# Two-block local attention ahead of two FFNs: masked scores of both key blocks merged by a minimum before the exp

## The edit

Within the window of 128 a query sees key c of its own block or key c of the block before, never both. The two masked 128-column score blocks of a step are therefore merged by an elementwise minimum (scores are negated, masked ones are huge), on VectorE, once for two steps. A step then has one exp over 132 columns in place of 260 and one transpose a head in place of two. The merged probabilities are multiplied with the values of the block before; for the own block's part GpSimd multiplies the transposed probabilities with a 0/1 triangle (`causal`), and TensorE multiplies the product with the differences of the values of neighbouring blocks (`value_steps`, GpSimd, once for each sequence and pair of heads). Block 1 now takes the sinks as a part of their own, as later blocks did. All transposes of a group fill one bank and are copied at once, by ScalarE, which also takes all copies of the sides; the lags grow by a group and the ring of probabilities from 6 to 12 steps. Left out below: buffers, semaphores, `probs_at` (a view of one head's columns), the set-up of masks and triangle, first loads, and some turns of the splitting that moved by a group.

```diff
+    segs, starts = [[(0, P, 0)]], [sinks]
+    columns = list(range(sinks)) + list(range(P))
+    for block in range(1, n_blocks):
+        before, own = ((block - 1) * P, P), (block * P, P)
+        if block % 2:
+            segs.append([(*before, sinks), (*own, P + sinks), (0, sinks, 0)])
+            starts.append(len(columns) - P - sinks)
+            columns += list(range(block * P, (block + 1) * P))
         else:
-            segs.append([((block - 1) * P, P, sinks), (block * P, P, P + sinks), (0, sinks, 0)])
-            starts.append(at[block - 1] - sinks)
-        if block and block % 2:
-            if block > 1:
-                columns += list(range((block - 1) * P, block * P))
-            at[block] = len(columns)
-            columns += list(range(block * P, (block + 1) * P))
-        elif block:
-            columns += list(range(block * P, (block + 1) * P)) + list(range(sinks))
-            at[block] = len(columns)
-        else:
-            columns += list(range(P))
+            segs.append([(*before, 0), (*own, P), (0, sinks, 2 * P)])
+            starts.append(len(columns) - P)
+            columns += list(range(block * P, (block + 1) * P)) + list(range(sinks)) + list(range(block * P, (block + 1) * P))
     return segs, starts, columns
...
+    PROBS_RING = 12
+
+    MASK_OF = [i if i < 4 else 2 + i % 2 for i in range(NB)]
+    MASK_AT = range(min(NB, 4))
+    MERGED_AT = [0 if i == 0 else SINKS if i % 2 else P for i in range(NB)]
+    EXP_AT = [0 if i % 2 else MERGED_AT[i] for i in range(NB)]
+    EXP_WIDTH = [P + (SINKS if i else 0) for i in range(NB)]
 
     BODY = BATCH * NB
     ALL_STEPS = HEAD_PAIRS * BODY
-    FIRST = 2 * P
-
-    T_LAG, D_LAG, S_LAG, V_LAG, X_LAG = 2, 2, 4, 4, 6
+    FIRST_KEYS = KEY_START[1] + WIDTH[1]
+
+    E_LAG, T_LAG, D_LAG, S_LAG, V_LAG, X_LAG = 2, 4, 4, 6, 6, 8
...
+        def both_steps(k, first, odd_first):
+            at, apart = ring(k) * WMAX * 2, WMAX + odd_first - first
+            return probs[:, at + 2 * first:at + 2 * first + 4 * apart].rearrange("p (k w) -> p k w", k=2)[:, :, 0:2 * P]
...
+            def own_part(it, k):
+                g, first = groups(it, k), 0 if BLOCK(k) else 2
+                pool.wait_ge(T_copied, g + 1)
+                if g == 0:
+                    pool.wait_ge(causal_ready, 1)
+                if due(g - 1):
+                    pool.wait_ge(out_ready, g - 1)
+                pool.sem_inc(own_begun, 1)
+                pool.tensor_tensor(own_probs_T[:, group_slot(k), first:4, :], probs_T[:, group_slot(k), first:4, :],
+                                   causal[:, :].unsqueeze(1).to_broadcast([P, 4 - first, P]), ALU.mult).then_inc(own_made, 1)
+
+            def step_values(it, s):
+                if s % NB == 1:
+                    b = s // NB
+                    pool.wait_ge(v_loaded[b], 48 * it + 48)
+                    pool.tensor_tensor(value_steps[b][:, :, :], values[b][:, 1:NB, :], values[b][:, 0:NB - 1, :], ALU.subtract
+                                       ).then_inc(steps_made, 1)
...
-            def exps(it, k, h):
-                act.wait_ge(masked, 2 * steps(it, k) + h + 1)
-                tile = probs[:, ring(k), 0:WIDTH[BLOCK(k)], h]
-                act.activation(tile, tile, ACT.Exp, bias=neg_max[:, ring(k), h:h + 1], scale=-1.0,
-                               accum_out=total[:, ring(k), h:h + 1]).then_inc(exps_ready, 1)
+            def exps(it, k):
+                act.wait_ge(merged, groups(it, k) + 1)
+                for h in range(2):
+                    tile = probs_at(k, h, EXP_AT[BLOCK(k)], EXP_WIDTH[BLOCK(k)])
+                    act.activation(tile, tile, ACT.Exp, bias=neg_max[:, ring(k), h:h + 1], scale=-1.0,
+                                   accum_out=total[:, ring(k), h:h + 1]).then_inc(exps_ready, 1)
 
             def transposed_to_sbuf(it, k):
-                n = len(WHOLE[BLOCK(k)]) * P
-                act.wait_ge(transposed, steps(it, k) + 1)
-                if due(groups(it, k) - 1):
-                    act.wait_ge(out_ready, groups(it, k) - 1)
-                act.activation(probs_T[:, k % 4, :, 0:n], transposed_at(k, n), ACT.Copy).then_inc(T_copied[0], 1)
+                g = groups(it, k)
+                act.wait_ge(transposed, g + 1)
+                if due(g - 1):
+                    act.wait_ge(out_ready, g - 1)
+                act.activation(probs_T[:, group_slot(k), :, :].rearrange("p c q -> p (c q)"), psum[:, 4 + group_slot(k), :], ACT.Copy
+                               ).then_inc(T_copied, 1)
 
             def sides_to_sbuf(it, k):
-                if group_slot(k) == 0:
-                    return
                 g = groups(it, k)
                 act.wait_ge(sides_ready, g + 1)
                 if due(g - 1):
                     act.wait_ge(x_copied, g - 1)
-                at = 0 if CUT[BLOCK(k)] else P
-                act.activation(sides[:, 1, at:3 * P], sides_at(at, 3 * P), ACT.Copy).then_inc(sides_copied[1], 1)
+                act.activation(sides[:, group_slot(k), :], sides_at(0, 3 * P), ACT.Copy).then_inc(sides_copied, 1)
...
+            unrolled([once_a_group(E_LAG, exps), once_a_group(S_LAG, sides_to_sbuf),
+                      once_a_group(E_LAG, lambda it, k: exps(it, k + 1)), once_a_group(T_LAG, transposed_to_sbuf)], first_splits)
...
-            def transposed_to_sbuf(it, k):
-                n = len(WHOLE[BLOCK(k)]) * P
-                dve.wait_ge(transposed, steps(it, k) + 1)
-                if due(groups(it, k) - 1):
-                    dve.wait_ge(out_ready, groups(it, k) - 1)
-                dve.tensor_copy(probs_T[:, k % 4, :, 0:n], transposed_at(k, n)).then_inc(T_copied[1], 1)
-
-            def sides_to_sbuf(it, k):
-                if group_slot(k):
-                    return
-                g = groups(it, k)
-                dve.wait_ge(sides_ready, g + 1)
-                if due(g - 1):
-                    dve.wait_ge(x_copied, g - 1)
-                at = 0 if CUT[BLOCK(k)] else P
-                dve.tensor_copy(sides[:, 0, at:3 * P], sides_at(at, 3 * P)).then_inc(sides_copied[0], 1)
+            def merge(it, k):
+                i = BLOCK(k)
+                dve.wait_ge(masked, 4 * groups(it, k) + 4)
+                if i:
+                    dve.tensor_tensor(both_steps(k, MERGED_AT[i], MERGED_AT[i + 1]), both_steps(k, 0, SINKS),
+                                      both_steps(k, P, P + SINKS), ALU.min).then_inc(merged, 1)
...
             def transposes(it, k):
-                if isinstance(it, int) and steps(it, k) == 0:
+                g = groups(it, k)
+                if isinstance(it, int) and g == 0:
                     pe.wait_ge(masks_ready, 1)
-                if due(groups(it, k)):
-                    pe.wait_ge(T_copied[k % 2], groups(it, k))
-                for h in range(2):
-                    pe.wait_ge(exps_ready, 2 * steps(it, k) + h + 1)
-                    for j, (_, _, column) in enumerate(WHOLE[BLOCK(k)]):
-                        last = pe.transpose(transposed_at(k, 2 * P)[:, h, j * P:(j + 1) * P],
-                                            probs[:, ring(k), column:column + P, h], identity[:, :])
+                if due(g - 1):
+                    pe.wait_ge(T_copied, g - 1)
+                for j in (k, k + 1):
+                    for h in range(2):
+                        pe.wait_ge(exps_ready, 4 * g + 2 * (j - k) + h + 1)
+                        last = pe.transpose(transposed_at(k, 2 * (j - k) + h), probs_at(j, h, MERGED_AT[BLOCK(j)], P), identity[:, :])
                 last.then_inc(transposed, 1)
 
             def side_transposes(it, k):
                 g = groups(it, k)
                 if isinstance(it, int) and g == 0:
-                    pe.wait_ge(sides_cleared, 1)
+                    pe.wait_ge(sides_cleared, 3)
                 pe.wait_ge(widened, g + 1)
                 if due(g):
-                    pe.wait_ge(sides_copied[1 - group_slot(k)], it * (BODY // 4) + (k - 2) // 4 + 1)
-                if CUT[BLOCK(k)]:
-                    pe.transpose(psum[0:4 * SINKS, 7, 0:P], both_sink_probs(k), identity[:, :])
+                    pe.wait_ge(sides_copied, g)
+                pe.transpose(psum[0:4 * SINKS, 7, 0:P], both_sink_probs(k), identity[:, :])
                 for j in range(2):
                     last = pe.transpose(sides_at((1 + j) * P, (2 + j) * P), inverse[:, group_slot(k), j, :], identity[:, :])
                 last.then_inc(sides_ready, 1)
 
             def values_product(it, k):
                 b, g, slot = PAIR(k), groups(it, k), group_slot(k)
-                if k % 2 == 0:
-                    pe.wait_ge(sides_copied[slot], it * (BODY // 4) + k // 4 + 1)
-                    if due(g):
-                        pe.wait_ge(x_copied, g)
-                pe.wait_ge(T_copied[k % 2], g + 1)
-                i = BLOCK(k)
-                if i == 0:
+                pe.wait_ge(sides_copied, g + 1)
+                if due(g):
```

(79 more changed lines are left out.)

85 lines of the change are left out of this document (37 added, 48 removed).

## What the kernel has to compute

```python
scale = 1.0 / np.sqrt(D)                      # B=2, H=8, S=768, D=64
scores = scale * np.matmul(q, k.transpose(0, 1, 3, 2))
keep = (pos[None, :] < 4) | ((rel >= 0) & (rel < 128))   # rel = query - key
scores = np.where(keep, scores, -1000000000.0)
a = np.exp(scores - np.max(scores, axis=-1, keepdims=True))
a = a / (np.sum(a, axis=-1, keepdims=True) + 1e-09)
x = np.matmul(a, v)                           # heads side by side: 1536 x 512
h = x @ w_in;  x = (h * np.clip(h + 3.0, 0.0, 6.0) / 6.0) @ w_out     # 512 -> 2048 -> 512
h = x @ w_in2; y = (h * (1.0 / (1.0 + np.exp(-1.702 * h)))) @ w_out2
```

## Where the time went without the edit

| | before |
|---|---|
| median of 3 runs | 607.16 us (606.81 to 607.42) |
| the profiled execution | 607.62 us, span 605.8 us |
| TensorE (PE) busy | 595.0 us (98%) |
| VectorE (DVE) busy | 410.4 us (68%) |
| ScalarE (ACT) busy | 273.0 us (45%) |
| GpSimd (POOL) busy | 168.3 us (28%) |
| chain that ended last | PE 88%, DVE 5%, issue 3%, ACT 2% |

### One profiled run, no edit

One profiled execution on the slowest core, in us unless ns is written; L12 is line 12 of the kernel. 1 busy time (PEld: TensorE's weight loads), 2 busy tenths in 40 slices (PEclk: granted clock), 3 DMA queues, 4 the chain that ended last, 5 costly groups with the idle time before them and its releaser, 6 DMA issues.

```text
span 605.8 us, 11129 instructions
## 1 busy us (share of the span) xinstructions
PE 595.0 (98%) x4080; PEld 528.6 (87%) x4080; DVE 410.4 (68%) x812; ACT 273.0 (45%) x587; POOL 168.3 (28%) x180
## 2 busy tenths in 40 slices
PE   6999999999999999999999999999999999999997
PEld 4878779888898999989898999989898999989896
DVE  4778996679997354665546987799755457554543
ACT  5778774546464232442324755456323225222322
POOL 3145341888920000000000797894000000000000
PEclk9999999999999999999999999999999999999999
DMA  5725282577885445453634558778647445465501
GB/s 191 273 90 175 88 304 70 189 256 262 306 344 196 170 155 209 137 228 121 221 142 156 190 207 299 261 266 319 219 153 248 186 150 216 134 217 203 211 31 70
DMA packets 16280, 119.09 MB, mean 197 GB/s; under 512 B 1904, under 2 KB 2288, under 8 KB 10096
## 3 DMA queue, kind: packets, MB, share of 16 engines
q1 hardware_dynamic: 16240, 118.60, 54.4%
HBM read 86.08 MB, written 32.51 MB: 196 GB/s over the span
## 4 chain that ended last, share of the span: by engine, by line
PE 88%; DVE 5%; issue 3%; ACT 2%; POOL 1%; DMA 1%; SPq 0%; DVEq 0%; ACTq 0%
PE psum L1020 12%; PE psum L1022 12%; PE psum L1021 12%; PE psum L1062 7%; PE psum L1063 7%; PE psum L1064 7%; PE psum L1058 6%; PE psum L1057 6%; PE psum L1059 6%; PE psum L950 4%; PE psum L990 3%; PE psum L961 3%; DVE gated L896 1%; PE psum L995 1%; POOL up_split L541 1%
## 5 line engine op out<-in xcount | busy, mean ns | idle before, releaser
L1020 PE MATMUL psum<-x_split,up_split 128*128 128x256 f32 x672 | 190.9, 284 | 0.5 <-POOL up_split L541 0.4
L1022 PE MATMUL psum<-x_split,up_split 128*128 128x256 f32 x672 | 190.1, 283 | 0.0
L1021 PE MATMUL psum<-x_split,up_split 128*128 128x256 f32 x672 | 190.1, 283 | 0.0
L1020 PEld LDWEIGHTS psum<-x_split,up_split 128*128 128x128 f32 x672 | 128.7, 192 | 4.9 <-POOL up_split L541 2.8
L1021 PEld LDWEIGHTS psum<-x_split,up_split 128*128 128x128 f32 x672 | 128.8, 192 | 1.6
L1022 PEld LDWEIGHTS psum<-x_split,up_split 128*128 128x128 f32 x672 | 128.8, 192 | 0.0
L541 POOL TENSOR_TENSOR up_split<-up_raw,up_split 128x512 fp32r<-128x512 f32 (+1 forms) x32 | 38.6, 1225 | 190.2 <-ACT up_split L628 190.2
L878 DVE TENSOR_TENSOR hidden<-psum,hidden 128x512 f32<-128x512 f32 x48 | 33.0, 687 | 77.7 <-PE psum L1022 77.7
L690 ACT ACTIVATE gated<-hidden,one_half 128x512 f32<-128x512 f32 x48 | 32.4, 716 | 100.3 <-DVE hidden L889 100.3
L1057 PE MATMUL psum<-gated_split,down_split 128*128 128x512 f32 x192 | 75.0, 391 | 0.0
L1062 PE MATMUL psum<-down_split,gated_split 128*128 128x512 f32 x192 | 75.0, 391 | 0.0
(11 more groups left out here) (77 smaller groups left out, 899.7 us busy)
## 6 DMA issues: line engine op xcount, KB each, us to landing
up_split<-kept_up SPq DMA_DIRECT2D x32, 1792.0 KB, 7.3
kept_up<-up_split SPq DMA_DIRECT2D x16, 1792.0 KB, 6.6
up_raw<-w SPq DMA_DIRECT2D x16, 512.0 KB, 8.5
down_raw<-w SPq DMA_DIRECT2D x16, 512.0 KB, 9.3
raw<-qk SPq DMA_DIRECT2D x7, 900.0 KB, 4.6
values<-v_keys SPq DMA_DIRECT2D x8, 384.0 KB
out<-y_stage SPq DMA_DIRECT2D x12, 256.0 KB, 8.5
raw<-qk SPq DMA_DIRECT2D x1, 388.0 KB, 3.9
```

Of the source, the lines that this page charges most:

```text
L1020: pe.matmul(product_at(q), w_high, x_high, start=d == 0, stop=False)
L1021: pe.matmul(product_at(q), w_high, x_low, start=False, stop=False)
L1022: last = pe.matmul(product_at(q), w_low, x_high, start=False, stop=d == 1)
```

## Expected

TensorE bounds the attention, then GpSimd becomes the limit and takes back most of 7 us; gains of 1.8 and 1.8 us less about 1.5 for the drain sum to -2 us: 605.0 us, range 599 to 611.

## Timing with the edit

The kernel now needs 2.2% more time.

| | before | changed |
|---|---|---|
| median | 606.98 us (606.47 to 607.42, 4 runs) | 620.67 us (618.51 to 621.5, 4 runs) |
| profiled execution, span | 607.62 us, 605.8 us | 618.51 us, 616.7 us |
| PE, DVE, ACT, POOL busy | 595.0, 410.4, 273.0, 168.3 us | 592.2, 414.4, 270.8, 213.5 us |

The ratio is 1.0222, 95% interval 1.0208 to 1.0235. TensorE has 40 matmul records fewer (4040 for 4080), as meant, and the kernel takes 13.7 us more.

What follows compares the result with a forecast made beforehand.

Steps and rivals of the forecast that it cites:

- TensorE limits the attention, and loses 7 us of work: Attention: TensorE 19.77 of 20 us busy; fewer transposes net 0.9 us for three groups, 7 us for all 24.
- The first six groups, without weights on GpSimd, keep 0.3 us each, the other 18 gain 0.1 each: Attention's 24 groups: first six gain 0.3 us each, 1.8 us; other 18 perhaps 0.1 each, 1.8 us.
- GpSimd works 3.5 to 3.8 us a group and becomes the limit, at the old pace of a group: GpSimd in 18 of 24 groups: product and value differences raise about 1.5 us to 3.5 to 3.8, taking back most gain.
- VectorE has 0.2 us a group less to do: VectorE, each group: loses a 0.67 us copy and half a sides copy, gains a minimum of about 0.7: 0.2 us less.
- The drain gives back 1.5 us: End of the attention: a minimum and a product more in the drain's chain give back about 1.5 us.
- The strongest way to the other side: GpSimd's operations at 1.7 us, 612 us: GpSimd's product and differences at 1.7 us or beyond beside busy VectorE, groups 4.0 us, time 612 us; slower overall 0.34.

## Afterwards

### Why the prediction was wrong

I had forecast 605.0 us (599 to 611), slower only if GpSimd's operations ran long; measured were 620.67 us. The main cause is the order of TensorE's round: the change puts the side transposes, which wait for the widened denominators, ahead of the scores, and with GpSimd in the path this closes a serial loop: scores, masks and reciprocal, widening on GpSimd, side transposes, next scores. Putting the scores first again in the changed kernel gave 611.04 us, 9.6 us back (7.5 us between executions at full clock, 7.1 of them ahead of the last mask, which then starts 0.85 us earlier than in the kernel before); that exchange alone made the kernel before 613.84 us, 6.9 us slower. The second cause is a longer drain, the stretch from the last mask to the first sum of the FFN: 15.44 us for 10.83, 4.6 us more. Between the two traces, 10.9 us apart, the loop and the drain account for 6.25 and 4.6 us; the rest of the 13.7 us between the medians goes with a lower granted clock in the other executions of the changed kernel.

- *TensorE limits the attention, and loses 7 us of work.* It was the limit, and 40 of its 4080 matmul records went. But the work removed stopped setting the time once TensorE waited: 16.08 us busy of 20, from 60 to 80 us, where it had been 18.80.
- *The first six groups, without weights on GpSimd, keep 0.3 us each, the other 18 gain 0.1 each.* Right in sign for the first six: the changed kernel was 1.1 us ahead at the seventh group (1.8 forecast). Over the other 18 it fell 7.4 us behind that, a loss of 0.4 us a group.
- *GpSimd works 3.5 to 3.8 us a group and becomes the limit, at the old pace of a group.* The load was sized nearly right: 18.30 of 20 us busy at about 4.0 us a group are 3.7 us. The step that failed is the one from load to time. It took GpSimd for a free-running engine and asked only whether its work fits in a group. Its widening is in the path between two other engines and stands in a fixed order behind product, differences and weights. Leaving out the whole product, 1.4 us a group, gave 616.27 us, only 4.4 us less; moving the widening, 0.5 us a group, to ScalarE gave 609.28 us, 11.4 us less; and a product of the same size in the kernel before, where the scores go first, cost 1.5 us.
- *Not in the sum at all:* the exchanged order on TensorE, in plain sight in the diff as the first line of its loop. I counted what each engine does and not what each first instruction of a round waits for.
- *VectorE has 0.2 us a group less to do.* Mis-sized: the minimum was put at 0.7 us and took 0.97 on average (0.69 at best), and most of the input's sums and remainders grew as well. One line's instructions (min/median/max in ns), of the kernel before and then of the changed one:

```profile
L801 DVE TENSOR_TENSOR x_sums<-x_all,x_sums x4: 404/410/949, 68.7 to 90.9; 128x256 f32<-128x256 f32 x4
```

```profile
L831 DVE TENSOR_TENSOR x_sums<-x_all,x_sums x4: 756/1098/1492, 71.8 to 99.3; 128x256 f32<-128x256 f32 x4
```

  The same subtraction of 256 elements went from 0.41 to 1.10 us (medians of four), while the normalising, whose one tensor comes from PSUM, stayed at 0.42 and 0.41 us. With a product that nothing reads on GpSimd in the kernel before it took 0.95 us: GpSimd's work on SBUF is what lengthens it. The Trainium skill, SBUF — State Buffer, "Who interferes with whom", says that a VectorE instruction with two SBUF inputs contends with a GpSimd instruction that reads SBUF; the trace agrees.
- *The drain gives back 1.5 us.* It gave back 4.6: from the start of the last mask to that of the first FFN sum 10.83 us before and 15.44 after. Part of it was VectorE's order there: with widening on ScalarE and a select for the product, normalising the older groups ahead of the input's last sums cut the drain from 14.96 to 13.78 us and the time from 607.86 to 605.44 us (by some 1.1 us between executions at full clock). No run shows where the other 3 us of drain come from; that the pipeline is a group longer is the likely reason.
- *The strongest way to the other side: GpSimd's operations at 1.7 us, 612 us.* They ran at 1.43 us for 512 elements on average, so that way didn't happen. Groups did grow to 3.9 to 4.3 us behind the first six, by the closed loop, and the time passed the price named by 9 us.
- *The clock* was in no term. The changed kernel's execution at full granted clock took 618.51 us, those at a mean of 0.994 to 0.997 took 620.54 to 621.5. Only the first has a trace, but other variants were traced with the fall. With the differences left out TensorE was busy 1.78 of 4 us and then ran at the level of 1.2 GHz for some 4 us, and the drain took 18.04 us; in three such variants, this one among them, it took 17.75 to 18.76 us, where five with the same order behind the loop and full clock took 14.80 to 15.67. That the 2 to 3 us between the changed kernel's own executions are the same thing is likely, not shown.

What isn't settled: the gains don't add up (4.4 us without the product, 6.6 without the differences, 11.4 with widening elsewhere, 9.6 with the old order), probably since they open the same loop; and why taking the differences two groups later brought the last mask forward by 2.4 us with widening on GpSimd and put it back by 2.1 us, and the time at full clock up by 3.0 us, with it on ScalarE.

The idea itself was sound. With widening on ScalarE, a triangular select on GpSimd for the product and VectorE's drain reordered, the kernel takes 605.44 us, ratio 0.9981 (0.9972 to 0.999); with the first down weights prepared ahead of the last normalising 603.82 us, a step that gives the kernel before 605.79 us. That leaves about 2 us of the 7 that TensorE's saved work had promised; the other steps, made for the changed kernel, were not tried in the kernel before.

### What to carry to other kernels

When a change gives work to an engine that is mostly idle, look first at what that engine already does in the path of others and in which order: here moving a copy of 0.5 us a group out from behind that engine's other work gained 11.4 us, and leaving out 1.4 us a group of the other work gained 4.4. When a diff reorders an engine's round, ask what the first instruction of the round waits for, and whether that waits for the round before. And time a deeper pipeline at both ends: with widening on ScalarE and the select the loop had gained 4.95 us, and a drain 4.1 us longer (14.96 us for 10.83) took most of it. And look at the clock of each execution before explaining a difference of 2 or 3 us between medians.

### What was unexpected of the hardware

- A triangular select of 128x512 fp32 on GpSimd took 0.62 to 1.09 us where the product with a triangle took 1.27 to 1.71 us, 1.43 on average. The Trainium skill, GPSIMD Engine Reference, "Elementwise — side-by-side cycle accounting", gives about 2.6 cycles an element for two inputs and 1.8 at best for a tight loop; at its 1.2 GHz that would be an estimated 1.11 and 0.77 us. The product is slower than that here, the select faster where nothing held it.
- A VectorE subtraction of 256 elements with both tensors in SBUF took 2.7 times as long in the kernel with the busy GpSimd (0.41 to 1.10 us, medians of four).
- A few microseconds of TensorE waiting at the end of a stage can be paid twice: with the differences left out it worked for 1.78 of 4 us, the clock fell within them (0.69 of full on average), it ran at 1.2 GHz for about the next 4, and the drain cost 3 us more than at full clock. But such a wait need not bring the clock down: with the widening on ScalarE and the differences later TensorE worked for 1.57 of 4 us, from 92 to 96 us, and the clock stayed at 1.00; and the changed kernel itself ran at full clock once and below it three times. What decides between the two isn't shown here.
